# Turning an expert's gathered rows by a store, a placed reload and VectorE squares instead of TensorE transposes

## What was changed

The gathered rows of the next tile are stored from `xg` to a DRAM buffer `xs`, in order, and loaded again into `xg_sq` by four loads whose runs of 32 numbers put each 32x32 square in its turned place; VectorE then transposes within the squares into `xg_T`. TensorE turns the rows of the first tile alone. `x_part` reads `xg_T` in SBUF instead of PSUM, and on both engines it now follows `w1_part`. ScalarE's copy of the rows (`keep`) moves ahead of `w1_part`. In all tiles but the last, VectorE makes gate, product and residual in one operation, in place of GpSimd's `sums`; `in_group` is made in the last tile alone. The table products repeat their columns (44 become 220, 4 become 256), and three fills between them go. The one-hot products behind the last tile run with `k` outermost.

```diff
         GATE = psum[0:UNITS, 3, 0:P]
-        TAB0 = psum[:, 6, 0:FIRST]
-        TAB = psum[:, 7, 0:COLS]
+        TAB0 = psum[:, 6, :]
+        TAB = psum[:, 7, :]
         routing = phase
...
         GX = [psum[:, 4, :], psum[:, 5, 0:SL]]
+        GT_PARTS = [xg_T[:, 0:2, :].rearrange("p k t -> p (k t)"), xg_T[:, 2, :]]
         GY = [psum[:, 6, 0:DM], psum[:, 7, 0:DM]]
...
             last = ahead_of_last(sp)
+            def turn_rows(t):
+                for i in range(SB):
+                    sp.wait_ge(xg_in[i], t * 16 + 2 * 16)
+                    sp.sem_inc(sp_turns, 1)
+                sp.wait_ge(sq_in, t * (16 * P // SQ))
+                sp.sem_inc(sp_turns, 1)
+                sp.dma_start(xs.rearrange("(a p) n -> p a n", p=P), xg[:, :, 0:DM]).then_inc(xs_out, 16)
+                ready(sp, gT_done, t * KD + (-1))
+                sp.sem_inc(sp_turns, 1)
+                sp.wait_ge(xs_out, t * 16 + 16)
+                sp.sem_inc(sp_turns, 1)
+                for q in range(P // SQ):
+                    sp.dma_start(xg_sq[q * SQ:q * SQ + SQ].rearrange("p k (a c) -> p k a c", c=SQ),
+                                 xs.rearrange("(a p) (k q c) -> q p k a c", p=SQ, q=P // SQ, c=SQ)[q]).then_inc(sq_in, 16)
             with sp.Fori(0, last) as t:
                 e = expert(t + 1)
                 ready(sp, w1l_done, t * KD + (KD - 1))
                 load_w1(e)
+                turn_rows(t)
                 ready(sp, w2l_done, t * QH + (QH - 1))
                 load_w2(e)
             ready(sp, w1l_done, last * KD + (KD - 1))
             load_w1(expert(last + 1))
+            turn_rows(last)
...
                 for i in range(SB):
-                    ready(pool, delta_done, t * SB + i)
-                    pool.sem_inc(turns, 1)
+                    ready(pool, delta_done, i)
                     at = bass.ds((t % 2) * SB + i, 1)
...
                 pool.sem_inc(turns, 1)
-                ready(pool, gx_done, t + 1)
+                pool.wait_ge(xs_out, t * 16 + 16)
                 pool.sem_inc(turns, 1)
                 columns(from_col, t + 2)
                 pool.wait_ge(cols_done, t * (2 * SB) + 2 * SB)
                 pool.sem_inc(turns, 1)
                 gather([x[:] for x in from_col])
                 gather_gates([x[:] for x in from_col])
-                sums(t)
                 scatter(t)
...
-            def x_part(t):
+            def turn(t):
+                dve.wait_ge(sq_in, t * (16 * P // SQ) + 16 * P // SQ)
+                for k in range(KD):
+                    nc.vector.transpose(xg_T[:, k, :], xg_sq[:, k, :]).then_inc(gT_done, 1)
+            def x_part(t, rows):
                 for i, (k0, k1) in enumerate(((0, 2), (2, 3))):
                     ready(dve, xgh_done, t * 2 + i)
-                    nc.vector.tensor_tensor(xg_lo[:, k0:k1, :].rearrange("p k t -> p (k t)"), GX[i],
+                    nc.vector.tensor_tensor(xg_lo[:, k0:k1, :].rearrange("p k t -> p (k t)"), rows[i],
                                             xg_hi[:, k0:k1, :].rearrange("p k t -> p (k t)").bitcast(F32),
...
             dve.wait_ge(tab_done, 1)
-            nc.vector.tensor_scalar(idx_tab[:], TAB, float(N), None, ALU.add).then_inc(tables, 1)
-            x_part(0)
-            tiles = tiles_used(dve)
-            with dve.Fori(0, tiles) as t:
+            nc.vector.tensor_scalar(idx_tab[:], TAB[:, 0:COLS], float(N), None, ALU.add).then_inc(tables, 1)
+            x_part(0, GX)
+            def tile(t):
                 for i in range(QH):
...
                                                    op0=ALU.max, op1=ALU.subtract).then_inc(hl_done, 1)
-                x_part(t + 1)
                 w1_part(t + 1)
-                dve.wait_ge(cols_done, t * (2 * SB) + SB)
-                for i in range(SB):
-                    nc.vector.tensor_tensor(in_group[:, i, :], to_col[i][:].bitcast(I32).to_broadcast([P, GT]), iota_p[:],
-                                            ALU.is_equal).then_inc(group_done, 1)
+                turn(t)
+                x_part(t + 1, GT_PARTS)
                 ready(dve, keep_done, t)
-                ready(dve, yg_done, t * SB + (-1))
+            def gate_of(t, i):
+                return x_keep[:, bass.ds((t % 2) * SB + i, 1), DM:DM + 1].rearrange("p o n -> p (o n)")
+            last = ahead_of_last(dve)
+            with dve.Fori(0, last) as t:
+                tile(t)
+                dve.wait_ge(sc_out, t * (16 * SB) + 16)
                 for i in range(SB):
                     ready(dve, gy_done, t * SB + i)
-                    nc.vector.tensor_scalar(delta[:, i, :], GY[i],
-                                            x_keep[:, bass.ds((t % 2) * SB + i, 1), DM:DM + 1].rearrange("p o n -> p (o n)"),
-                                            None, ALU.mult).then_inc(delta_done, 1)
+                    rows = x_keep[:, bass.ds((t % 2) * SB + i, 1), 0:DM].rearrange("p o n -> p (o n)")
+                    nc.vector.scalar_tensor_tensor(out=yg[:, i, :], in0=GY[i], scalar=gate_of(t, i), in1=rows,
+                                                   op0=ALU.mult, op1=ALU.add).then_inc(yg_done, 1)
+            tile(last)
+            dve.wait_ge(cols_done, last * (2 * SB) + SB)
+            dve.sem_inc(dve_turns, 1)
+            for i in range(SB):
+                nc.vector.tensor_tensor(in_group[:, i, :], to_col[i][:].bitcast(I32).to_broadcast([P, GT]), iota_p[:],
+                                        ALU.is_equal).then_inc(group_done, 1)
+            for i in range(SB):
+                ready(dve, gy_done, last * SB + i)
+                nc.vector.tensor_scalar(delta[:, i, :], GY[i], gate_of(last, i), None, ALU.mult).then_inc(delta_done, 1)
...
-            def x_part(t):
-                ready(act, gx_done, t)
+            def x_part(rows):
                 for i, (k0, k1) in enumerate(((0, 2), (2, 3))):
-                    nc.scalar.copy(xg_hi[:, k0:k1, :].rearrange("p k t -> p (k t)"), GX[i]).then_inc(xgh_done, 1)
+                    nc.scalar.copy(xg_hi[:, k0:k1, :].rearrange("p k t -> p (k t)"), rows[i]).then_inc(xgh_done, 1)
             def keep(t):
                 nc.scalar.copy(x_keep[:, bass.ds((t % 2) * SB, SB), :], xg).then_inc(keep_done, 1)
-            x_part(0)
+            ready(act, gx_done, 0)
+            x_part(GX)
             tiles = tiles_used(act)
...
                     nc.scalar.activation(h_hi[:, blk, :].rearrange("p k t -> p (k t)"), HP[i], ACT.Relu).then_inc(hh_done, 1)
-                x_part(t + 1)
-                w1_part(t + 1)
                 free(act, yg_done, t * SB + (SB - 1), SB)
                 for i in range(SB):
                     act.wait_ge(xg_in[i], t * 16 + 2 * 16)
                 act.wait_ge(gate_in, t * (16 * SB) + 2 * 16 * SB)
                 keep(t + 1)
+                w1_part(t + 1)
+                ready(act, gT_done, t * KD + (KD - 1))
+                x_part(GT_PARTS)
...
             def piece(dst, v, i):
-                return pe.matmul(dst, pos_oh[:, i, :], v[:, i, :], start=(i == 0), stop=(i == UNITS - 1))
+                times = BANK // 2 // v.shape[2]
+                wide = v[:, i:i + 1, :].to_broadcast([P, times, v.shape[2]])
+                return pe.matmul(dst[:, 0:times * v.shape[2]].rearrange("p (r c) -> p r c", r=times), pos_oh[:, i, :], wide,
+                                 start=(i == 0), stop=(i == UNITS - 1))
             for i in range(UNITS):
                 if i % CH == 0:
-                    if i:
-                        fill(1)
                     pe.wait_ge(pos_done, i // CH + 1)
...
-            def transpose_g(t):
+            def transpose_g():
                 for i in range(SB):
-                    pe.wait_ge(xg_in[i], t * 16 + 16)
-                    pe.sem_inc(pe_turns, 1)
+                    pe.wait_ge(xg_in[i], 16)
                     for k in range(KD):
...
                         ins.then_inc(hp_done, 1)
-                transpose_g(t + 1)
                 for i in range(SB):
-                    free(pe, delta_done, t * SB + i, SB)
+                    free(pe, yg_done, t * SB + i, SB)
                     c = slice(i * P, (i + 1) * P)
...
                               start=(i == 0), stop=False, skip_group_check=True)
-            pe.wait_ge(group_done, tiles * SB)
-            pe.sem_inc(pe_turns, 1)
-            for part, split_done in ((d_hi, dhi_done), (d_lo, dlo_done)):
-                for i in range(SB):
-                    pe.wait_ge(split_done, i + 1)
-                    final = part is d_lo and i == SB - 1
-                    for k in range(KD):
+            pe.wait_ge(group_done, SB)
+            for k in range(KD):
+                for part, split_done in ((d_hi, dhi_done), (d_lo, dlo_done)):
+                    for i in range(SB):
+                        if k == 0:
+                            pe.wait_ge(split_done, i + 1)
```

(26 more changed lines are left out.)

## The program it belongs to

```python
def _moe_ref(x, w_skip, w_gate, w1, w2):
    out = x.copy()
    do_compute = x @ w_skip > 0
    xc = x[do_compute]
    logits = xc @ w_gate
    e_idx = np.argmax(logits, axis=1)
    probs = softmax(logits)
    gate_w = probs[np.arange(len(xc)), e_idx]
    for e in range(E):                       # E = 8, w1[e] 384x1024, w2[e] 1024x384
        mask = e_idx == e
        h = np.maximum(xc[mask] @ w1[e], 0.0)
        y[mask] = gate_w[mask, None] * (h @ w2[e])
    out[do_compute] = xc + y
    return out

def _moe2_ref(x, w_in, w_out):               # 384x2048, 2048x384
    h = x @ w_in
    return (h * np.clip(h + 3.0, 0.0, 6.0) / 6.0) @ w_out
```

## Where the time went without the edit

| what | value |
| --- | --- |
| median of 3 runs | 718.29 us (718.0 to 719.11) |
| the profiled execution's own time | 718.06 us |
| its span | 716.0 us |
| TensorE matmul busy over the span | 693.3 us (97%) |
| VectorE, ScalarE, GpSimd busy | 446.7, 289.2, 168.6 us |
| granted TensorE clock, 155 to 176 us | 0.78 |
| granted TensorE clock, 192 to 306 us | 1.00 in each stretch |
| DMA engines' busy share, 225 to 241 us | 0.57, 223 GB/s |
| VectorE busy, 225 to 241 us | 14.12 us of 16.00 |

### Its profile

The page is one execution under the profiler, slowest core; times in us unless marked ns, Lnnn a source line. Parts: engine busy times, 40 slices in busy tenths (PEclk is TensorE's granted clock), DMA queues, the critical chain, the costliest instruction groups (busy, mean ns, idle before and its releaser), DMA issues.

```text
span 716.0 us, 14067 instructions
## 1 busy us (share of the span) xinstructions
PE 693.3 (97%) x5011; PEld 597.8 (83%) x5011; DVE 446.7 (62%) x622; ACT 289.2 (40%) x529; POOL 168.6 (24%) x202
## 2 busy tenths in 40 slices
PE   5989898999999999999999999999999999999998
PEld 4777787779999999988888888888888888888886
DVE  6999999976788888887564334433443443344332
ACT  1324243431655555565544333433333342334332
POOL 9644444313466666630000000000000000000000
PEclk9999999997999999999999999999999999999999
DMA  8988887154466665644332100400040031001001
GB/s 338 358 295 308 295 296 286 68 206 150 148 226 237 224 237 216 222 146 147 107 70 68 21 0 0 88 0 0 0 88 0 0 72 16 0 0 44 1 1 44
DMA packets 56383, 89.93 MB, mean 126 GB/s; under 512 B 35427, under 2 KB 42271, under 8 KB 51109
## 3 DMA queue, kind: packets, MB, share of 16 engines
q1 hardware_dynamic: 46304, 74.03, 31.2%
q10 hardware_dynamic: 7236, 9.67, 3.8%
q0 software_dynamic: 2816, 5.88, 2.4%
HBM read 73.07 MB, written 17.32 MB: 126 GB/s over the span
## 4 chain that ended last, share of the span: by engine, by line
PE 83%; DVE 10%; issue 4%; POOL 1%; ACT 1%; ACTq 0%; DVEq 0%; POOLq 0%
PE psum L1210 24%; PE psum L1212 24%; PE psum L1211 24%; PE psum L1117 3%; DVE attention L648 3%; DVE attention L667 2%; DVE attention L684 2%; DVE attention L675 1%; PE psum L1174 1%; PE psum L1066 1%; PE psum L1145 1%; PE psum L1206 1%; PE psum L1129 1%; PE psum L1076 1%; PE psum L1047 1%
## 5 line engine op out<-in xcount | busy, mean ns | idle before, releaser
L867 DVE SCALAR_TENSOR_TENSOR last<-last,psum 128x512 f32<-128x512 f32 x96 | 66.0, 688 | 145.1 <-ACT last L1008 145.1
L1008 ACT ACTIVATE last<-psum,three 128x512 f32<-128x512 f32 x96 | 66.2, 689 | 151.2 <-PE psum L1212 151.2
L1210 PE MATMUL psum<-xT_hi,wm_hi 128*128 128x512 f32 x288 | 112.1, 389 | 1.0 <-DVE xT_lo L852 1.0
L1212 PE MATMUL psum<-xT_hi,wm_lo 128*128 128x512 f32 x288 | 112.0, 389 | 0.0
L1211 PE MATMUL psum<-xT_lo,wm_hi 128*128 128x512 f32 x288 | 112.0, 389 | 0.0
L1210 PE MATMUL psum<-g_hi,wm_hi 128*128 128x512 f32 x288 | 112.0, 389 | 0.0
L1211 PE MATMUL psum<-g_lo,wm_hi 128*128 128x512 f32 x288 | 112.0, 389 | 0.0
L1212 PE MATMUL psum<-g_hi,wm_lo 128*128 128x512 f32 x288 | 112.0, 389 | 0.0
L871 DVE TENSOR_TENSOR g_lo<-last,g_hi 128x512 fp32r<-128x512 f32 x96 | 66.5, 693 | 67.3 <-ACT g_hi L1011 67.3
L1011 ACT CAST g_hi<-last 128x512 fp32r<-128x512 f32 x96 | 59.7, 622 | 75.2 <-DVE last L867 75.2
L1210 PEld LDWEIGHTS psum<-xT_hi,wm_hi 128*128 128x128 f32 x288 | 54.1, 188 | 12.8 <-issue 1.6
(11 more groups left out here) (160 smaller groups left out, 1183.7 us busy)
## 6 DMA issues: line engine op xcount, KB each, us to landing
experts<-w_in_dram SPq DMA_DIRECT2D x17, 1536.0 KB, 6.8
attention<-wrkv_dram SPq DMA_DIRECT2D x24, 1024.0 KB, 7.2
attention<-wrkv_dram SPq DMA_DIRECT2D x24, 260.0 KB, 4.1
last<-wm_in_dram SPq DMA_DIRECT2D x16, 384.0 KB, 3.2
xa_dram<-attention ACTq DMA_DIRECT2D x24, 192.0 KB, 2.6
xb_dram<-attention ACTq DMA_DIRECT2D x24, 192.0 KB, 3.2
x_in<-xb_dram SPq DMA_DIRECT2D x60, 64.0 KB, 2.3
out_dram<-last SPq DMA_DIRECT2D x5, 768.0 KB, 3.8
```

The source lines that it names most:

```text
L867: nc.vector.scalar_tensor_tensor(out=g6[i], in0=rel[i], scalar=6.0, in1=FP[i], op0=ALU.min, op1=ALU.mult).then_inc(g6_done, 1)
L1008: nc.scalar.activation(rel[i], FP[i], ACT.Relu, bias=three[:, 0:1]).then_inc(rel_done, 1)
L1210: pe.matmul(dst, a_hi, b_hi, start=first, stop=False)
L1212: return pe.matmul(dst, a_lo, b_hi, start=False, stop=last)
```

## On the chip

Slower: a run takes 1.0% more time than it did.

The changed kernel took 726.16 us (median; 725.42 to 727.86) against 718.70 us for the kernel before in the same session: a ratio of 1.0101, 95% interval 1.0081 to 1.0121. It is slower by about 7.5 us. The profiled execution took 725.71 us and spans 723.6 us, 7.6 us more than before. In the sessions of the experiments the kernel before took 717.9 to 719.9 us in 19 executions and 720.6 to 723.1 us in the other 16, all of them counted as fast, so the ratios there, which are to its mean, depend on how many fell into either group.

What follows compares the result with a forecast made beforehand. TensorE was taken as the bound in the experts' tiles. From 718.3 us, 3 us for the tiles and 3 us for the wide table products gave 712.3 us; the prediction was 712.5 us, range 707.5 to 721.

Steps and rivals of the forecast that it cites:

- TensorE is the bound and a tile's transposes are worth 0.66 us: Experts' tiles: TensorE never idles; removing six transposes saves 0.66 us per 17.07 us period, 5.3 us over eight if nothing else binds.
- The chain of casts, subtractions and squares: Experts' tiles: ScalarE's and VectorE's work from the last h_hi cast to the split rows, ending some 16.7 us in.
- the 0.3 us of wait: Experts' tiles: products end at 16.4 us, the chain at 16.7, leaving a gain near 0.35 us a tile.
- That chain ends some 16.7 us into a tile: Experts' tiles: casts, subtractions and VectorE's transposes end about 0.3 us after the products; gain 3 us in all.
- Wide products keep the clock up and give 3 us: Ahead of the tiles: 24 narrow table products take 4.95 us at a lowered clock; widening gives some 3 us with fills.
- Gains and losses behind the last tile cancel: At the end: reordered products give under 1 us; VectorE reaches the last delta later and loses about as much.
- The other side: Experts' tiles: rows or w2 late behind weight loads, TensorE waits 1.5 us each, clock gain lost: 725 us; slower 0.21.

## Afterwards

### Why the prediction was wrong

The main cause: the next rows wait for a store and a reload of full size. With both cut to 16 KB, and every wait, order and operation of the change kept, the kernel took 717.40 us, 0.9972 of the kernel before; the whole change took 726.16 us, 1.0101 of it. With TensorE turning every tile's rows again, and the splits in their former order, it was 715.47 us (0.9932), and with transfers of full size that nothing waited for 718.08 us (0.9963), at 0.90 busy DMA engines. Above the run with TensorE's turn, waits or traffic alone cost 2 to 3 us, hardly clear of noise; both together cost 9 to 12 us.

The rows now go through a serial chain over one `xg` and SyncE's one stream: gather, store to DRAM, reload in 32x32 squares, VectorE's transposes within the squares. A gather lands in 8.4 us instead of 6.1. The detour's bytes are not the main reason, for with transfers of 16 KB it was still 7.8 us, and 5.6 without the detour. The load of w2 stands behind store and reload in SyncE's stream, and in the fourth tile, for example, the gather is issued 0.4 us behind it instead of 6.4 (246.09 and 245.71 us, before 246.61 and 240.20); that they slow each other is likely but was not tested.

- **TensorE is the bound and a tile's transposes are worth 0.66 us.** Right: with the detour's transfers made small, tiles three to seven took 16.68 us against 17.07, a gain of 0.39 us a tile where 0.35 was forecast. The chain of casts, subtractions and squares, put at 16.7 us, was sized well; in the change itself two tiles took 16.66 and 16.68 us. But the terms listed for it (8.3, 0.60, 0.84, about 0.98 for the first of w1's casts, 3.48, 1.05, 0.5 and 0.65) add up to 16.4 us, so the 0.3 us of wait that the forecast rests on was not in its terms.
- **"That chain ends some 16.7 us into a tile", in every tile.** This is the step that failed. It counted the engines' work from the last h_hi cast on and took the copy to find its data, and the squares to have landed, by then. In the first tile neither held. The copy of the second tile's rows began 12.6 us into the tile (187.31 us), where the sum had 8.9, because it waits for the gates; and the squares came at 195.9 us, 11.3 us after the rows had landed and 3.29 us after VectorE was free for them. TensorE idled 6.21 us, and the lower clock behind that (products 0.217 us apart instead of 0.111) took 3.1 us more; with the transfers cut to 16 KB it still idled 2.94 us, so about half of the idle time comes from store and reload and half from the late copy. The first two tiles lost 9.3 us in place of gaining 0.7. In the fifth to seventh the squares were late again (gathers took about 9.5 us on the chain of waits), and the tiles took 17.15 to 17.65 us, so nothing was gained there.
- **Wide products keep the clock up and give 3 us.** The mechanism was right: the clock from 155 to 176 us rose from 0.78 to 1.00, 24 products took 2.96 us where they had taken 5.29 (0.21 us each on the chain of waits, not 0.22 as forecast), and the stretch from the first table product to the first tile shrank by 4.0 us. All seven traces with the wide products were granted 1.00 there, but the 0.78 is from one execution, and wide columns without the removal of the three fills were not tried. But part of this gain can't be kept: the second tile's rows are gathered when the first tile's rows and gates have been copied, and the gates landed no earlier (copy at 179.15 against 179.69 us). With TensorE turning every tile's rows, the first tile began 2.9 us earlier than in the kernel before and the second only 1.4 us earlier.
- **Gains and losses behind the last tile cancel.** Wrong. The reordered products were to give under 1 us, and VectorE, reaching the last delta later, to lose about as much. The gain was right, 0.93 us (5.46 to 4.53 with the last turn left out); the loss was 3.5 us, so the stretch grew by 2.6 us. The last tile stores, reloads and turns rows that nothing uses, VectorE waits for them ahead of the last delta, and the first dense rows are loaded behind them in SyncE's stream. Without this last turn the stretch was 4.53 us instead of 8.07, and the kernel's ratio 1.0022 instead of 1.0101.
- **The other side, 725 us by rows or w2 that arrive late behind the weight loads.** It named nearly the cause, and nearly the time by luck, with a wrong distribution: not 1.5 us in each tile with the clock gain lost, but 9.3 us in the first two tiles and 2.6 us at the end, with the clock gain kept ahead of the tiles. It was given too little weight: no term of the sum followed one tile's rows from their landing to the first product, though the path gained two transfers, one behind the other.

### What to carry to other kernels

Before work is moved from a busy engine to a path through DRAM, add up the whole chain from the data's arrival to its use, transfers and issues included, for the first turn too, where nothing has been done ahead; here it was 13.9 us, ending 3.29 us after the engine that needed it was free, for 0.66 us saved. Judge a shared buffer and a shared issuing stream with the transfers at their loaded times, because waits and traffic that each cost 2 to 3 us cost 9 to 12 together. And leave out the turn that prepares a tile which never comes: it cost 3.5 us at the end.

### What the runs showed of the hardware

A busy share of the DMA engines of 0.87 to 0.94 (stretches from 209 to 306 us) didn't slow the tiles of a kernel whose added transfers were issued without waits (they stayed at 17.07 us), while 0.79 to 0.83 with a serial chain went with tiles of up to 17.65 us where 16.68 was possible. Idle stretches of TensorE of 2.9 and 6.2 us were both followed by products of 240 columns 0.21 us apart instead of 0.11, the lower of the two clock levels. The Trainium skill, "TensorE: Matmul & The Clock Gate", section "What's actually happening", gives the two levels as 1.2 and 2.4 GHz by activity; the factor of two here agrees. A VectorE transpose of 128x256 took 0.404 us, 0.6 of one of 128x512 and not half.
